# A last slot whose hidden rows are turned between two halves of the slot ahead's sums, and an earlier fetch of the first weight chunks

**Profile.** The page is one execution under the profiler, slowest core; times in us unless marked ns, Lnnn a source line. Parts: engine busy times, 40 slices in busy tenths (PEclk is TensorE's granted clock), DMA queues, the critical chain, the costliest instruction groups (busy, mean ns, idle before and its releaser), DMA issues.

```text
span 1585.7 us, 20540 instructions
## 1 busy us (share of the span) xinstructions
PE 1537.2 (97%) x7280; PEld 1253.9 (79%) x7281; DVE 665.1 (42%) x1065; ACT 493.1 (31%) x827; POOL 59.2 (4%) x81
## 2 busy tenths in 40 slices
PE   6999999999999999999999999999999977999996
PEld 4878778888888888888888888888888866888885
DVE  6555654345333433443343345333422235635221
ACT  5543352224222322332232224222312231534211
POOL 2000000000000000000000000000000001111110
PEclk9999999999999999999999999999999987999998
DMA  8601252223412422232222222312211233533110
GB/s 255 182 17 33 68 185 94 67 67 113 122 59 80 122 78 67 74 113 67 67 93 94 67 67 93 116 51 85 77 29 32 85 133 141 185 109 139 40 46 11
DMA packets 97268, 143.57 MB, mean 91 GB/s; under 512 B 16608, under 2 KB 50400, under 8 KB 97184
## 3 DMA queue, kind: packets, MB, share of 16 engines
q1 hardware_dynamic: 92192, 128.55, 25.5%
q0 software_dynamic: 4160, 12.85, 2.6%
q10 hardware_dynamic: 832, 1.05, 0.2%
HBM read 98.88 MB, written 43.25 MB: 90 GB/s over the span
## 4 chain that ended last, share of the span: by engine, by line
PE 94%; DVE 2%; DMA 1%; issue 1%; ACT 1%; SPq 0%; DVEq 0%; POOL 0%; ACTq 0%; POOLq 0%
PE PS L904 15%; PE PS L905 14%; PE PS L906 14%; PE PS L887 7%; PE PS L889 7%; PE PS L888 7%; PE PS L674 3%; PE PS L1066 2%; PE PS L1089 2%; PE PS L1067 2%; PE PS L1068 2%; PE PS L1091 2%; PE PS L1090 2%; PE PS L1076 1%; PE PS L663 1%; PE PS L946 1%
## 5 line engine op out<-in xcount | busy, mean ns | idle before, releaser
L1566 DVE SCALAR_TENSOR_TENSOR hTl<-PS,hTh 128x512 fp32r<-128x512 f32 x256 | 177.0, 691 | 586.2 <-ACT hTh L1228 586.1
L904 PE MATMUL PS<-w2h,hTh 128*128 128x512 f32 x1024 | 405.1, 396 | 0.0
L906 PE MATMUL PS<-w2h,hTl 128*128 128x512 f32 x1024 | 398.9, 390 | 0.0
L905 PE MATMUL PS<-w2l,hTh 128*128 128x512 f32 x1024 | 398.9, 390 | 0.0
L1228 ACT ACTIVATE hTh<-PS 128x512 fp32r<-128x512 f32 x256 | 153.0, 598 | 686.3 <-PE PS L889 686.3
L904 PEld LDWEIGHTS PS<-w2h,hTh 128*128 128x128 f32 x1024 | 192.2, 188 | 50.1 <-issue 10.5
L906 PEld LDWEIGHTS PS<-w2h,hTl 128*128 128x128 f32 x1024 | 192.2, 188 | 40.8
L905 PEld LDWEIGHTS PS<-w2l,hTh 128*128 128x128 f32 x1024 | 192.4, 188 | 38.1
L887 PE MATMUL PS<-aTh,swh 128*128 128x512 f32 x512 | 201.6, 394 | 6.1 <-DVE swl L1562 3.2
L889 PE MATMUL PS<-aTh,swl 128*128 128x512 f32 x512 | 199.8, 390 | 0.0
L888 PE MATMUL PS<-aTl,swh 128*128 128x512 f32 x512 | 199.8, 390 | 0.0
(11 more groups left out here) (235 smaller groups left out, 1571.6 us busy)
## 6 DMA issues: line engine op xcount, KB each, us to landing
sw_rows<-swout SPq DMA_DIRECT2D x124, 256.0 KB, 3.6
swraw<-sw_rows SPq DMA_DIRECT2D x496, 64.0 KB, 2.2
raw<-in_moe_w SPq DMA_DIRECT2D x10, 2048.0 KB
w1raw<-in_moe_w SPq DMA_DIRECT2D x70, 256.0 KB, 4.0
w2raw<-in_moe_w SPq DMA_DIRECT2D x64, 256.0 KB, 3.3
x_rows<-acc SPq DMA_DIRECT2D x16, 256.0 KB, 2.7
x_in<-in_x POOLq DMA_DIRECT2D x12, 256.0 KB, 5.4
sw_rows<-first_out SPq DMA_DIRECT2D x4, 256.0 KB, 3.8
```

The lines of the kernel that those rows point to most:

```text
L904: mm(PS[:, 4 + j, :], hTh[:, i % 2, ts], w2h[:, fc, :], start=(fc == 0), stop=False)
L905: mm(PS[:, 4 + j, :], hTh[:, i % 2, ts], w2l[:, fc, :], start=False, stop=False)
L906: last = mm(PS[:, 4 + j, :], hTl[:, i % 2, ts], w2h[:, fc, :], start=False, stop=(fc == CF - 1))
L1566: V.scalar_tensor_tensor(out=hTl[:, i % 2, :], in0=PS[:, 0, :], scalar=0.0, in1=hTh[:, i % 2, :].bitcast(F32), op0=ALU.max, op1=ALU.subtra ...
```

**Starting point.**

| what | us |
|---|---|
| median of 3 runs | 1589.41 (1587.93 to 1589.81) |
| the profiled execution | 1587.42 |
| its span, first to last instruction | 1585.7 |
| PE busy | 1537.2 (97%) |
| DVE, ACT busy | 665.1, 493.1 |
| PE's granted clock, mean over the span | 0.986 |

**Computes.**

```python
def _attn_ref(x, state):                       # x [4,8,512,64], state [4,8,32,64]
    a = softmax(scale * x @ state.T);  xread = a @ state
    a2 = softmax(scale * state @ x.T); sread = a2 @ x
    return concatenate([xread, sread], axis=2)

def _moe_ref(x, w_gate, w1, w2):               # E = 8, w1 [8,512,1024], w2 [8,1024,512]
    P = exp(x @ w_gate - max);  8 times: normalise P by rows, by columns, times N / E
    for e in range(E):
        out += P[:, e:e + 1] * (maximum(x @ w1[e], 0.0) @ w2[e])

def _moe2_ref(x, w_gate, w_output_gate, w1, w2):
    e_idx = argmax(x @ w_gate, axis=1)
    for e in range(E):
        mask = e_idx == e
        h = maximum(x[mask] @ w1[e], 0.0)
        out[mask] = gate_w[mask] * eom[mask, e] * (h @ w2[e])
```

**Change tried.** Three things are done in the tail and one in the front.

In the tail, `last_slot` and the two `load_of` of the last two slots are read ahead of the loop (they stay in registers), and the sums of slot end - 1 are cut into two halves of 12 matmuls, with the transposes of slot end between them. Since `hsTh` and `hsTl` are still being read then, the last slot's turned rows go to buffers of their own, `end_hsTh` and `end_hsTl` (laid over `x2T` and over the `xgT` buffers, which nobody needs by then), and its sums go to bank 6 in place of bank 5. DVE takes `low_hsT(end)` ahead of `scale_y(end - 1)`.

```diff
+            end = pe.snap(pe.value_load(last_slot[0:1, 0:1], min_val=0, max_val=SLOTS - 4) + 3)
+            next_load, end_load = load_of(end - 1), load_of(end)
             with pe.Fori(0, PAIRS_LOOPED) as k:
...
-            end = pe.value_load(last_slot[0:1, 0:1], min_val=0, max_val=SLOTS - 4) + 3
-            slot_hidden(end, load_of(end))
-            load = load_of(end - 1)
-            slot_output(end - 1, load)
-            load = load_of(end)
+            slot_hidden(end, end_load)
+            pe.wait_ge(split2_lo, next_load * 4 + 4)
+            pe.wait_ge(hsT_lo, end)
+            pe.wait_ge(ys_ready, end - 1)
+            slot_sums(next_load, range(CF // 2), hsTh, hsTl, 5)
             slot_hidden_transposes(end)
-            slot_output(end, load)
+            slot_sums(next_load, range(CF // 2, CF), hsTh, hsTl, 5).then_inc(slot_done, 1)
+            pe.wait_ge(split2_lo, end_load * 4 + 4)
+            pe.wait_ge(hsT_lo, end + 1)
+            slot_sums(end_load, range(CF), end_hsTh, end_hsTl, 6).then_inc(slot_done, 1)
```

```diff
+            low_hsT(end, end_hsTh, end_hsTl)
             scale_y(end - 1, 0)
-            low_hsT(end)
-            scale_y(end, 1)
+            scale_y(end, 1, 6)
```

```diff
-        w1raw_more, _ = place("w1raw_more", [P, BANK], F32, h_at + 4 * 4 * BANK + 4 * 3 * D)
+        w1raw_more, _ = place("w1raw_more", [P, CF, BANK], F32, w2_at)
...
-                if m > W1_RING:
+                if m >= CF:
                     sp.wait_ge(w1_lo, m - W1_RING + 1)
...
-            load_w1(0)
-            load_w1(2)
+            for m in range(CD):
+                load_w1(m)
+            load_w1(4)
             load_w2(0)
+            load_w1(5)
+            load_w1(6)
             load_w2(1)
-            load_w1(4)
+            load_w1(7)
             load_w2(2)
-            direct_sw(0)
-            load_w1(5)
-            direct_sw(1)
-            direct_sw(2)
-            direct_sw(3)
-            load_w1(6)
             load_w2(3)
             for k in range(CD):
+                direct_sw(k)
+            for k in range(CD):
                 store_sw(k)
-            load_w1(7)
...
-            for m in (1, 3):
-                e, half, c = chunk_of(m)
-                act.dma_start(w1_raw(m), w1[e, c * P:(c + 1) * P, half * BANK:(half + 1) * BANK]).then_inc(w1_here(m)[0], 16)
...
+                if 3 <= k < CF:
+                    act.wait_ge(w1_lo, k + 1)
```

More of the change, by code:

```diff
@@ L179, in attention_then_two_moes @@
         hsTl = moe2("hsTl", [P, CF, P], F32R)
+        xgT_at = m_at[0]
         xgTh = moe2("xgTh", [P, CD, P], F32R)
@@ L188, in attention_then_two_moes @@
         load_tab = moe2("load_tab", [P, 2, E], I32)
+        end_hsTh, _ = place("end_hsTh", [P, CF, P], F32R, x2T_at)
+        end_hsTl, _ = place("end_hsTl", [P, CF, P], F32R, xgT_at)
         src_row = moe2("src_row", [P, SLOTS], U32)
@@ L220, in attention_then_two_moes @@
         x0_loaded, x0_copied = [sem(f"x0_loaded{c}") for c in range(CD)], [sem(f"x0_copied{c}") for c in range(CD)]
-        w1_more_loaded = sem("w1_more_loaded")
+        w1_more_loaded = [sem(f"w1_more_loaded{m}") for m in range(3, CF)]
         zeroed = sem("zeroed")
@@ L295, in w1_raw @@
         def w1_raw(m):
-            return w1raw_more[:, :] if m == 3 else w1raw[:, m % W1_RING, :]
+            return w1raw_more[:, m, :] if 3 <= m < CF else w1raw[:, m % W1_RING, :]
         def w1_here(m):
-            if m == 3:
-                return w1_more_loaded, 16
-            return w1_loaded[m % W1_RING], 16 * (m // W1_RING + (0 if m % W1_RING == 0 and m else 1))
+            if 3 <= m < CF:
+                return w1_more_loaded[m - 3], 16
+            return w1_loaded[m % W1_RING], 16 * (1 if m < 3 else (m - 2) // W1_RING)
         def chunks_at(i):
@@ L395, in load_w2 @@
                     sp.wait_ge(w2_ready, k - W2_RING + 1)
-                if k == 3:
-                    sp.wait_ge(w1_lo, CD)
                 e, fc = k // CF, k % CF
@@ L1077, in slot_hidden_transposes, with slot_sums @@
                 last.then_inc(hsT_done, 1)
+            def slot_sums(load, fcs, th, tl, bank):
+                hi = pe.snap((load % 2) * (4 * WHALF) + 2 * WHALF)
+                lo = pe.snap(hi + WHALF)
+                for c in fcs:
+                    w_hi = wsplit[:, bass.ds(hi + c * D, D)]
+                    w_lo = wsplit[:, bass.ds(lo + c * D, D)]
+                    mm(PS[:, bank, :], th[:, c, :], w_hi, start=(c == 0), stop=False)
+                    mm(PS[:, bank, :], th[:, c, :], w_lo, start=False, stop=False)
+                    last = mm(PS[:, bank, :], tl[:, c, :], w_hi, start=False, stop=(c == CF - 1))
+                return last
             def slot_output(s, load):
@@ L1083, in slot_output @@
                     pe.wait_ge(ys_ready, s)
[L1084 to L1092, removed]
+                slot_sums(load, range(CF), hsTh, hsTl, 5).then_inc(slot_done, 1)
             slot_transposes(0, 0)
@@ L1426, in relu_h, with high_hsT @@
                 A(hs[:, :].rearrange("p (u n) -> p u n", u=2), PS[:, 1:3, :], ACT.Relu).then_inc(hs_ready, 1)
-            def high_hsT(s):
+            def high_hsT(s, th):
                 act.wait_ge(hsT_done, s + 1)
-                A(hsTh[:, :, :].rearrange("p (u v) n -> p u (v n)", u=2), PS[:, 3:5, :], ACT.Copy).then_inc(hsT_hi, 1)
+                A(th[:, :, :].rearrange("p (u v) n -> p u (v n)", u=2), PS[:, 3:5, :], ACT.Copy).then_inc(hsT_hi, 1)
             def next_load(s):
@@ L1445, in slot @@
                 high_xgT(s + 1)
-                high_hsT(s)
+                high_hsT(s, hsTh)
                 with act.If(last):
@@ L1468, in _ @@
             relu_h(end)
-            high_hsT(end)
+            high_hsT(end, end_hsTh)
         @block.vector
@@ L1858, in low_xgT, with low_hsT, scale_y @@
                                 ALU.subtract).then_inc(xgT_lo, 1)
-            def low_hsT(s):
+            def low_hsT(s, th, tl):
                 dve.wait_ge(hsT_hi, s + 1)
                 two = lambda v: v.rearrange("p (u v) n -> p u (v n)", u=2)
-                V.tensor_tensor(two(hsTl[:, :, :]), PS[:, 3:5, :], two(hsTh[:, :, :].bitcast(F32)), ALU.subtract).then_inc(hsT_lo, 1)
-            def scale_y(s, par):
+                V.tensor_tensor(two(tl[:, :, :]), PS[:, 3:5, :], two(th[:, :, :].bitcast(F32)), ALU.subtract).then_inc(hsT_lo, 1)
+            def scale_y(s, par, bank=5):
                 dve.wait_ge(slot_done, s + 1)
@@ L1869, in scale_y @@
                 weight = slot_tab[:, 1, s:s + 1] if isinstance(s, int) else slot_tab[:, 1, bass.ds(s, 1)]
-                V.tensor_scalar(ys[:, par, :], PS[:, 5, :], weight, None, ALU.mult).then_inc(ys_ready, 1)
+                V.tensor_scalar(ys[:, par, :], PS[:, bank, :], weight, None, ALU.mult).then_inc(ys_ready, 1)
             def slot(s, par):
@@ L1881, in slot @@
                     scale_y(s - 1, 1 - par)
-                low_hsT(s)
+                low_hsT(s, hsTh, hsTl)
                 with dve.If(last):
```

**Effect.** The kernel needs nearly the same time, 0.38% less.

| | median us (lowest to highest), 5 runs each |
|---|---|
| before | 1589.41 (1587.93 to 1589.81) |
| changed | 1583.65 (1580.28 to 1584.68) |
| ratio | 0.9962, 95% interval 0.9948 to 0.9977 |

What follows compares the result with a forecast made beforehand. PE, busy 97% of the span, bounds the kernel, so only its waits and low clock can yield. 2.7 + 1.7 + 1.45 - 1.45 + 1.25 = 5.65 us off 1589.41 gives 1583.8, range 1580.8 to 1586.6 (8 in 10).

Steps and rivals of the forecast that it cites:

- The tail's overlap: Last two slots: with the sums halved around the transposes, PE starts the last sums 2.7 us sooner.
- two bounds that met at 11.9 us: Last hidden product to last sums: PE's own work 11.9 us, reading of the turned rows 11.94, against 14.66 before.
- The tail's clock: Last 24 matmuls: full clock without the 2.59 us wait, 5.6 us in place of 7.32, gain 1.7 (bounds 0 and 1.7).
- The loads behind the loop: Ahead of the last hidden product: without two register loads the 1.67 us issue wait falls to 0.2, gain 1.45.
- The same loads ahead of slot 3: Between slot 2's transposes and slot 3's first matmul: three loads make PE stand still 1.45 us (bounds 0 and 2.2).
- 0.75 of lead: At slot 3: the time by which PE's sequencer is still ahead of the array, set against 2.2 us of loads.
- the rival in which the hoisted loads are free: Ahead of slot 3: sequencer is 2.2 us or more ahead, so no 1.45 us stall; 1582.3 us, chance 0.13.
- The queue of 64: PE's instruction queue: by the skill's depth it would hold 32 pairs or 7.3 us, hiding the three loads.
- The front up to the third hidden product: Front: ACT's waits for chunks 5 and 7 go, 0.65 and 0.6 us, together 1.25 (bounds 0 and 2.7).
- So I take it that this wait moves with PE: Front, behind the third hidden product: the wait for the copies behind `keep_sw(6)` shifts earlier with PE, keeping the 1.25 us.
- The signs of being wrong: Whole kernel: prediction is wrong if copies land late behind the burst or a new low clock spell shows anywhere.
- The slower rival: Front: twelve-chunk burst holds up the copies, first hidden product some 6 us late; about 1591 us, chance 0.05.

Runs made afterwards that it cites:

- front_only: New front of the changed kernel with the tail of the kernel before, loads back behind the loop; 1587.36 us, ratio 0.9992 to before.
- spread: Changed kernel with its three register loads moved into slots 1 and 2, behind the issue of the hidden products; 1580.28 us, ratio 0.9952 to before.
- six_loads: Changed kernel with three further register loads ahead of the loop, six in all; one run, 1584.76 us.
- after_again: The changed kernel itself, run again as the measure for its parts; 1581.70 us, ratio 0.9962 to before.
- after_ctrl: The changed kernel itself, run on the same chip as the kernels that join spread loads and held fetch; 1582.52 us, ratio 0.9963 to before.
- x_late4: Changed kernel with POOL's fetch of the third x held until four copies of the next state products landed; 1580.98 us, ratio 0.9959 to before.
- x_late8: Changed kernel with POOL's fetch of the third x held until all eight copies of the next state products landed; 1581.07 us, ratio 0.9957 to before.
- tail_only: New tail of the changed kernel with the front of the kernel before (chunk buffers, SP's queue order); 1584.73 us, ratio 0.9978 to before.

**Why the prediction was right, and where it was not.**

The total, 1583.8 forecast and 1583.65 measured, is closer than its parts deserve. Executions of one kernel lie some 4 us apart, and later medians of the changed kernel were 1581.70 and 1582.52, so the last 0.15 us are luck. The two profiled executions differ by only 2.8 us of span, where the sum said 5.65: 4.3 won in the tail, 1.1 lost in the front, and 0.3 lost in the looped slots, which I can't place.

- **The tail's overlap.** Forecast 2.7 from two bounds that met at 11.9 us. Measured 14.66 - 11.90 = 2.76. The cover of the second half was enough by 0.24 us (1568.78 - 1568.54). Right.
- **The tail's clock.** Forecast 1.7, with 0 as a bound. Measured 7.32 - 5.84 = 1.48. It is no accident of one profile: `front_only` has the spell too, behind the same wait. The step was right in kind and 0.2 too high: the first of the last matmuls takes 0.33 us until the next, and the others (1574.22 - 1569.11) / 22 = 0.232 each and not 0.227.
- **The loads behind the loop.** Forecast 1.45, measured 1.67 - 0.28 = 1.39. Right.
- **The same loads ahead of slot 3.** Forecast a new stall of 1.45, measured 1.12 to 1.17 of idle time, and 1.37 from transposes to matmul against `spread`. I had 2.2 for three loads and 0.75 of lead. `six_loads` measures 2.45 for three; if the first three cost the same, the lead was 2.45 - 1.37 = 1.1. Both terms were then some 0.3 too low, and they cancelled. Right in the mechanism, and the rival in which the hoisted loads are free falls in all profiles that have them there. The queue of 64 that the Trainium skill (TensorE: Matmul & The Clock Gate, "Architectural detail") gives does not become 7 us of lead in this kernel.
- **The front up to the third hidden product.** Forecast 1.25. Measured 0.75 for the first product (0.65 forecast), then 2.15 in one profile and 1.56 in the other at the third. The waits for both chunks went, as said. Mis-sized by 0.3 to 0.9, to the good.
- **The step that failed** is "So I take it that this wait moves with PE", on `keep_sw(6)`. In the first profile the copies did not move with PE. SP issued them 1.4 us sooner, but the last one landed at 40.48, where before ACT's step behind them came at 40.68, and PE, now 2.15 us early, had to wait 2.00 us and then lost clock. In three further profiles (`after_again`, `front_only`, `after_ctrl`) they landed at about 39 and PE did not wait. I had put their slowness down to full DMA engines, and held that it would ease when two chunks and w2[3] had left the stretch. It did not ease: the engines stayed full (35 to 40 us: 1.00 now, 1.04 before), and the median copy took 5.0 us after 5.3. What I did not ask is whose transfers make the copies slow. It is POOL's fetch of x, which stood beside them in the kernel before and stayed there; `x_late4` and `x_late8` show it.
- **The signs of being wrong.** I had written that the prediction is wrong if a new low spell of the clock shows anywhere. In the first profile one does, from 42.7 us on behind the 2.00 us of waiting, and by that sign the front's part was wrong in this execution. Its 1.1 us lost lie outside my bounds for it, 0 and 2.7. In the ten other profiles with the new front, PE keeps the full clock from 41 to 65 us, and the value taken was right, or too low, for them.
- **The slower rival**, that the burst holds up what follows it, did not come. The queue kept 381 GB/s from 10 to 15 us, and by 20 to 25 us the engines had a share of 0.47.

Against the profile of before the parts add up, by measurement, to 2.76 + 1.48 + 1.39 - 1.37 = 4.3 for the tail (3.5, interval 2.1 to 4.9, by `tail_only`) and 1.6 for the front where the copies are in time (1.3 by `front_only`): 5.9, and the three measurements of the whole ratio (0.9962, 0.9962, 0.9963) give 5.9 to 6.0 (5.8 by the medians of the first).

**What to carry to other kernels.**

A register load costs nothing only while the sequencer is ahead of the array, so before moving one, find in the trace how far ahead it is at the new place, and spread the loads over places with lead instead of making them in a row. When a stage is made earlier, the transfers that it will wait for next must come earlier as well: look for everything that shares the DMA engines with them, in other engines' queues too, and ask whether that is wanted so soon. A wait on PE costs more than its length where it is followed by the lower clock, and two halves of a long accumulation are a simple cover for the reading of a result in between.

**What the runs showed that I had not expected.**

- Idle times of PE of 1.12 to 1.67 us from slot 2 on were followed by no low clock, those of 2.41, 2.59 and 3.57 us were, in every profile that has them, and the matmuls then took 0.63 in place of 0.39 us. For the price of such a spell the rows give 7.32 - 5.84, about 1.5 us. In the front a wait of 2.00 us was also followed by one.
- A copy of 64 KB from SBUF to SBUF took 2.1 us without a fetch of 1 MB by another queue beside it, and up to 6.8 us with it.
- The lower clock between the two mixtures begins and ends at other moments in each execution of the same instructions, and the stretch from the last 24 router products to the transposes of slot 0 took from 35.8 to 38.8 us.
